# First two attention steps written out with own places for the weights, and the order of transposes in the expert loop

### Which function is being tuned?

```python
# attention: q, k, v (4, 8, 768, 64), chunks of 32 queries, 16 keys left and 8 right, 8 memory keys
scores = scale * np.matmul(q_c, k_full.transpose(0, 1, 3, 2))
a = np.exp(scores - np.max(scores, axis=-1, keepdims=True))
a = a / (np.sum(a, axis=-1, keepdims=True) + 1e-09)
out[:, :, c_start:c_end] = np.matmul(a, v_full)
# x: (3072, 512)
h = x @ w_in                                   # 512 -> 1024
e = np.exp(h - h_max)
solu = h * (e / (np.sum(e, axis=-1, keepdims=True) + 1e-09))
ln = (solu - mu) / np.sqrt(var + 1e-06) * g_ln
x = ln @ w_out                                 # 1024 -> 512
# experts
logits = x @ w_gate
e_idx = np.argmax(logits, axis=1)
gate_w = probs[np.arange(N), e_idx]
eom = 1.0 / (1.0 + np.exp(-(x @ w_output_gate)))
h = np.maximum(x[mask] @ w1[e], 0.0)           # 512 -> 1024
out[mask] = gate_w[mask, None] * eom[mask, e, None] * (h @ w2[e])
```

### What was edited?

The first steps of the first stage are written out for every engine, and the shared loop walk begins one step later. Each of the eight weight pieces has a place of its own (`weights0` to `weights7`, in the space of the first expert slot) in place of six shared staging places. `k` of the first two blocks and the four `w_in` pieces are issued on ScalarE's queue, the rest on SyncE's. The fold is done in two parts: four products of 32 columns each (one per quarter of the model dimension, in four column groups), copied by ScalarE, and a sum over the quarters by a selection matrix. Products wait for single weight pieces. In the tile loop the transposes of the next rows move behind five chunks of the output product, next to those of the relu. Declarations of semaphores and the layout of the constants are left out below.

```diff
--- before.py
+++ after.py
@@ -149,8 +151,11 @@
 
 
         slots = nc.alloc_sbuf_tensor_at("slots_hi_lo_0", [P, 2 * EW], F32R, offset=slot0)
-        wout_t = nc.alloc_sbuf_tensor_at("wout_t", [P, KD * DF], F32, offset=slot0)
-        gate_fold = nc.alloc_sbuf_tensor_at("gate_fold", [P, KF, 2 * E], F32, offset=slot0 + KD * DF * 4)
+        rs = Region(slot0, SLOT)
+        weights = [rs.take(f"weights{c}", [P, CH], F32) for c in range(EW // CH)]
+        wout_t = rs.take("wout_t", [P, KD * DF], F32)
+        fold_parts = rs.take("fold_parts", [P, DF], F32)
+        gate_fold = rs.take("gate_fold", [P, KF, 2 * E], F32)
         slots_b = nc.alloc_sbuf_tensor_at("slots_hi_lo_1", [P, 2 * EW], F32R, offset=slot1)
 
@@ -249,7 +243,8 @@
         y_ps = bank(4)
         y2_ps = [bank(n)[:, 0:YB] for n in (4, 5)]
         y_both = bank(4, 2).rearrange("p (b n) -> p b n", n=BANK)[:, :, 0:YB]
-        fold_ps = bank(5)[:, 0:KF * 2 * E]
+        parts_ps = bank(4, 2)
+        fold_ps = bank(4)[:, 0:KF * 2 * E]
         score_ps = bank(6, 2)
         tot_late_ps = bank(6)[:, NBLK * E:NBLK * E + E]
@@ -350,7 +347,7 @@
         def walk_a(eng, step):
 
 
-            for s in range(1, 4):
+            for s in range(2, 4):
                 step(At(0, s))
             with eng.Fori(2, NBLK // 2 - 1) as n:
@@ -420,27 +417,22 @@
                 sp.wait_ge(x2_s, b.i + 1)
                 sp.dma_start(x2_dram[bass.ds(b.i * P, P), :], x2[b.par][:, :]).then_inc(store_s[b.par], 16)
 
-            def load_weights(pieces):
-
-                for c in pieces:
-                    if c in STAGE_AFTER:
-                        sp.wait_ge(win_lo_s, STAGE_AFTER[c])
-                    sp.dma_start(stage[STAGE[c]][:, :], w_in[:, c * CH:(c + 1) * CH]).then_inc(stage_in[STAGE[c]], 16)
-
-
-            load_qk(At(0, 0))
+            def load_w_out(c):
+                sp.dma_start(weights[c][:, :], w_in[:, c * CH:(c + 1) * CH]).then_inc(weights_s[c], 16)
+
+
+            sp.dma_start(q_sb[0][:, :, :].rearrange("p a n -> p (a n)"), q_in[0, :, :]).then_inc(load_s[0], 16)
             sp.dma_start(consts_bf[:, :], const_bf_in).then_inc(mask_in_s, 16)
-            load_qk(At(0, 1))
-            load_weights(range(0, 2))
+            sp.dma_start(q_sb[1][:, :, :].rearrange("p a n -> p (a n)"), q_in[1, :, :]).then_inc(load_s[1], 16)
             sp.dma_start(consts[:, :], const_in).then_inc(const_in_s, 16)
             load_v(At(0, 0))
-            load_weights(range(2, 4))
-            load_v(At(0, 1))
             sp.dma_start(gates_w[:, :], gates_in).then_inc(late_in_s, 16)
             sp.dma_start(g_col[:, :], g_in).then_inc(late_in_s, 16)
-            load_weights(range(4, EW // CH))
+            for c in range(W1C // CH, EW // CH):
+                load_w_out(c)
+            load_v(At(0, 1))
+            load_qk(At(0, 2))
             sp.dma_start(wout_t[:, :], wout_t_in).then_inc(wout_t_s, 16)
-            load_qk(At(0, 2))
             load_v(At(0, 2))
 
             def step(s):
@@ -449,6 +441,7 @@
                     load_v(s + 2)
                 store(s + -1)
 
+            step(At(0, 1))
             walk_a(sp, step)
             store(At(0, NBLK - 2))
@@ -479,11 +472,14 @@
             pool.wait_ge(rstep_s, 4)
 
 
-            for c in range(W1C // CH):
-                staged(pool, c)
+            for c in (0, 1, 3):
+                pool.wait_ge(weights_s[c], 16)
                 pool.wait_ge(split_hi, c + 1)
-                nc.gpsimd.tensor_tensor(win_lo[:, c * CH:(c + 1) * CH], stage[STAGE[c]][:, :],
-                                        win_hi[:, c * CH:(c + 1) * CH].bitcast(F32), ALU.subtract).then_inc(win_lo_s, 1)
+                for m in range(2):
+                    at, half = c * CH + m * DM, slice(m * DM, (m + 1) * DM)
+                    last = nc.gpsimd.tensor_tensor(win_lo[:, at:at + DM], weights[c][:, half],
+                                                   win_hi[:, at:at + DM].bitcast(F32), ALU.subtract)
+                last.then_inc(win_lo_s[c], 1)
 
             def root(b):
@@ -517,9 +513,10 @@
                 nc.gpsimd.tensor_tensor(lo, stage[1][:, :], hi.bitcast(F32), ALU.subtract).then_inc(pool_hi, 1)
                 pool.wait_ge(pool_hi, c * 2 + 2)
 
-            pool.wait_ge(wout_lo_s, (EW - W1C) // CH)
             root(At(0, 0))
             root(At(0, 1))
+            pool.wait_ge(wout_lo_s, (EW - W1C) // CH)
+            pool.wait_ge(fold_lo_s, 1)
             with pool.Fori(1, 1 + EW // CH // 2) as n:
                 for m in range(2):
@@ -586,14 +583,14 @@
             def high_weights(pieces):
 
                 for c in pieces:
-                    staged(act, c)
+                    act.wait_ge(weights_s[c], 16)
@@ -640,6 +637,10 @@
                 at_least(act, logc_s, b.i - 1)
                 nc.scalar.activation(x2[b.par][:, :].rearrange("p (h n) -> p h n", h=2), y_both, ACT.Copy,
                                      scale=rstd[:, b.par:b.par + 1]).then_inc(x2_s, 1)
+
+            def copy_parts():
+                act.wait_ge(parts_ps_s, 1)
+                nc.scalar.activation(fold_parts[:, :], parts_ps, ACT.Copy).then_inc(parts_s, 1)
 
             def high_fold():
@@ -681,19 +682,37 @@
                 at_least(act, out_ps_s, t.i - 1)
                 nc.scalar.activation(rT_hi[t.par][:, :], turn_ps, ACT.Copy).then_inc(rthi_s, 1)
 
-            high_weights(range(0, 2))
+            def load_k(b):
+                act.dma_start(k_sb[b][:, :, :, :].rearrange("p a c n -> p (a c n)"), k_in[b, :, :]).then_inc(load_s[b], 16)
+
+            load_k(0)
+            load_k(1)
+            for c in range(W1C // CH):
+                act.dma_start(weights[c][:, :], w_in[:, c * CH:(c + 1) * CH]).then_inc(weights_s[c], 16)
+            high_weights(range(0, 1))
             exp_scores(At(0, 0))
-            high_weights(range(2, W1C // CH))
+            high_weights(range(1, 3))
             copy_probsT(At(0, 0))
             exp_scores(At(0, 1), prob_start)
             high_x(At(0, 0))
+            high_weights(range(3, 4))
+            act.wait_ge(late_in_s, 32)
+            high_weights(range(4, 6))
             copy_probsT(At(0, 1))
-            act.wait_ge(late_in_s, 32)
-            high_weights(range(W1C // CH, EW // CH))
+            high_weights(range(6, 7))
             high_x(At(0, 1))
             exp_h(At(0, 0))
+            copy_parts()
             square_u(At(0, 0))
+            high_u(At(0, 0))
+            high_weights(range(7, 8))
+            exp_scores(At(0, 2))
             high_fold()
+            copy_probsT(At(0, 2))
+            exp_h(At(0, 1))
+            high_x(At(0, 2))
+            square_u(At(0, 1))
+            scale_y(At(0, 0))
             walk_a(act, step)
             last = At(0, NBLK - 1)
@@ -746,25 +765,29 @@
         def _(dve):
             nc.vector.memset(ones_bf[:, :], 1.0).then_inc(const_s, 1)
 
-            def low_weights():
-
-                for c in range(W1C // CH, EW // CH):
-                    staged(dve, c)
-                    dve.wait_ge(split_hi, c + 1)
-                    for m in range(2):
-                        k = 2 * (c - W1C // CH) + m
-                        last = nc.vector.scalar_tensor_tensor(
-                            wout_lo[:, k * YW:k * YW + DM], stage[STAGE[c]][:, m * DM:(m + 1) * DM],
-                            g_col[:, k:k + 1], wout_hi[:, k * YW:k * YW + DM].bitcast(F32),
-                            ALU.mult, ALU.subtract)
-                    last.then_inc(wout_lo_s, 1)
+            def low_w_in(c):
+                dve.wait_ge(weights_s[c], 16)
+                dve.wait_ge(split_hi, c + 1)
+                nc.vector.tensor_tensor(win_lo[:, c * CH:(c + 1) * CH], weights[c][:, :],
+                                        win_hi[:, c * CH:(c + 1) * CH].bitcast(F32), ALU.subtract).then_inc(win_lo_s[c], 1)
+
+            def low_w_out(c):
+                dve.wait_ge(weights_s[c], 16)
+                dve.wait_ge(split_hi, c + 1)
+                for m in range(2):
+                    k = 2 * (c - W1C // CH) + m
+                    last = nc.vector.scalar_tensor_tensor(
+                        wout_lo[:, k * YW:k * YW + DM], weights[c][:, m * DM:(m + 1) * DM],
+                        g_col[:, k:k + 1], wout_hi[:, k * YW:k * YW + DM].bitcast(F32),
+                        ALU.mult, ALU.subtract)
+                last.then_inc(wout_lo_s, 1)
 
             def wide(ap, n):
                 return ap.unsqueeze(2).to_broadcast([P, ap.shape[1], n])
 
             masks = consts_bf[:, C_MASK:C_IOTA_BF].rearrange("p (a n) -> p a n", a=POS)
 
-            def softmax_a(b, pr=prob, ps=score_ps):
+            def add_mask(b, pr=prob, ps=score_ps):
 
                 dve.wait_ge(score_s, b.i + 1)
@@ -772,10 +795,17 @@
                 nc.vector.tensor_tensor(
                     pr[:, :, :], ps.rearrange("p (u n) -> p u n", u=NU)[:, :, 0:KEYS],
```

(96 more changed lines are left out.)

### What does the profiler show before the change?

The page is one execution under the profiler, slowest core; times in us unless marked ns, Lnnn a source line. Parts: engine busy times, 40 slices in busy tenths (PEclk is TensorE's granted clock), DMA queues, the critical chain, the costliest instruction groups (busy, mean ns, idle before and its releaser), DMA issues.

```text
span 769.5 us, 16591 instructions
## 1 busy us (share of the span) xinstructions
PE 738.9 (96%) x5512; PEld 644.5 (84%) x5513; DVE 444.2 (58%) x752; ACT 303.6 (39%) x466; POOL 186.0 (24%) x350
## 2 busy tenths in 40 slices
PE   2899999999999999999989999999999999999995
PEld 2799899989898998999878788888888888888884
DVE  4567678877867676767846736323646454544321
ACT  3424434444443444344325435224534444453220
POOL 4102435443321112112220312122121212212121
PEclk9989999999999999999999999999999999999998
DMA  9702442343223212312016444310535261601000
GB/s 290 275 0 71 145 146 97 96 160 127 69 81 124 69 69 89 117 69 69 29 43 236 163 154 152 129 55 23 177 113 205 94 243 54 245 23 46 22 27 21
DMA packets 22922, 84.98 MB, mean 110 GB/s; under 512 B 4078, under 2 KB 4334, under 8 KB 20976
## 3 DMA queue, kind: packets, MB, share of 16 engines
q1 hardware_dynamic: 16944, 67.66, 25.1%
q0 software_dynamic: 5952, 16.98, 7.1%
HBM read 73.74 MB, written 14.09 MB: 114 GB/s over the span
## 4 chain that ended last, share of the span: by engine, by line
PE 93%; DMA 3%; issue 1%; DVE 1%; POOL 1%; SPq 0%; DVEq 0%; ACT 0%; POOLq 0%; ACTq 0%
PE banks L1095 76%; PE banks L1240 3%; PE banks L1126 3%; PE banks L1145 3%; PE banks L1116 3%; PE banks L1108 2%; DMA k_sb<-k_win 2%; PE banks L1217 2%; PE banks L1167 1%; DMA stage<-w_both 1%; POOL win_lo L485 1%; SPq L409 0%; DVE uT_lo L793 0%; DVE he L804 0%; DVEq L395 0%
## 5 line engine op out<-in xcount | busy, mean ns | idle before, releaser
L1095 PE MATMUL banks<-slots_hi_lo,rT_hi 128*128 128x512 f32 x464 | 148.4, 401 | 0.2 <-issue 0.2
L1095 PE MATMUL banks<-slots_hi_lo,xsT_hi 128*128 128x512 f32 x464 | 124.5, 390 | 0.3 <-DVE xsT_lo L957 0.3
L1095 PEld LDWEIGHTS banks<-slots_hi_lo,xsT_hi 128*128 128x128 f32 x464 | 86.8, 188 | 18.6 <-issue 0.7
L1095 PEld LDWEIGHTS banks<-slots_hi_lo,rT_hi 128*128 128x128 f32 x464 | 83.1, 189 | 15.1 <-issue 0.4
L1095 PE MATMUL banks<-slots_hi_lo,rT_lo 128*128 128x512 f32 x232 | 90.8, 391 | 0.0
L556 POOL DMA_INDIRECT out<-ys,rows_out x29 | 30.1, 1039 | 238.5 <-DVE ys L1063 238.5
L1095 PE MATMUL banks<-wout_hi,uT_hi 128*128 128x264 f32 x384 | 82.7, 296 | 2.0 <-DVE uT_lo L793 2.0
L1055 DVE TENSOR_TENSOR slots_hi_lo<-raw_w,slots_hi_lo 128x1024 fp32r<-128x1024 f32 x56 | 65.0, 1223 | 27.5 <-ACT slots_hi_lo L724 27.5
L676 ACT ACTIVATE r_sb<-banks 128x1024 f32<-128x1024 f32 x29 | 29.7, 1026 | 123.9 <-PE banks L1095 123.9
L1095 PE MATMUL banks<-wout_hi,uT_lo 128*128 128x264 f32 x384 | 78.0, 285 | 0.0
L1095 PE MATMUL banks<-wout_lo,uT_hi 128*128 128x264 f32 x384 | 77.9, 284 | 0.0
(11 more groups left out here) (166 smaller groups left out, 1212.2 us busy)
## 6 DMA issues: line engine op xcount, KB each, us to landing
raw_w<-experts SPq DMA_DIRECT2D x14, 2048.0 KB, 7.3
k_sb<-k_win SPq DMA_DIRECT2D x24, 384.0 KB, 3.6
v_sb<-v_win SPq DMA_DIRECT2D x24, 384.0 KB, 4.8
x_rows<-x SPq DMA_DIRECT2D x24, 264.0 KB, 2.1
q_sb<-q_t SPq DMA_DIRECT2D x24, 256.0 KB, 2.7
stage<-experts POOLq DMA_DIRECT2D x8, 512.0 KB, 5.4
stage<-w_both SPq DMA_DIRECT2D x4, 512.0 KB, 7.0
wout_t<-w_out_t SPq DMA_DIRECT2D x1, 2048.0 KB, 13.0
```

The costliest lines, as they stand in the source:

```text
L1095: ins = mm(o, lhs, rhs(part, k, n), start=(k == first and lhs is not None and part == 0 and parts == (0, 1)), stop=(k == final and parts = ...
```

### How fast was the old version?

| what | value |
|---|---|
| median of three runs | 775.51 us (773.63 to 777.45) |
| profiled execution, its own time | 771.23 us |
| its span | 769.5 us |
| PE busy | 738.9 us, 96% |
| DVE, ACT, POOL busy | 444.2, 303.6, 186.0 us |
| PE share of the chain that ended last | 93% |
| DMA moved | 84.98 MB |
| DMA and PE busy, first 10 us | 0.82 of 16 engines; 3.12 us |
| DMA and PE busy, 10 to 20 us | 1.04 of 16 engines; 2.19 us |
| granted clock, 40 to 50 us | 0.66 of full |

### What was predicted before the run?

The prediction took TensorE to bound the kernel, busy 738.9 of 769.5 us. It summed 775.5 - 11 (start, fold, half pace) + 1.5 (softmax wait) + 0.5 (last tile) to about 767; predicted 767.0 us, range 763.0 to 771.5.

### Did it help?

Run time went down by 1.5%.

The changed kernel takes 761.84 us (median of four runs, 761.49 to 763.58); the kernel before took 776.48 us beside it (773.63 to 779.37). The measured ratio is 0.9847, with a 95% interval of 0.9812 to 0.9882: faster by 1.2 to 1.9%, 9 to 15 us. (It is not the quotient of these two medians, which is 0.981; against the 773.99 us that 20 later runs of before gave, the quotient is 0.984.) The median lies 1.2 us under the predicted range, and the ratio times the 775.51 us that the forecast started from is 763.6 us, at its lower edge.

The account below looks back on a forecast made before the run.

Parts of the forecast that it names:

- The start: Start of the kernel: first product near 21 us, saving 3.5 us, and no keys' wait for the third block, 1.8 us.
- The fold's work: Fold of the gates, 8.52 us before: quarters side by side 1.7 us, new sum 2.1 us, so 4.7 us saved.
- The clock: Product after the old fold: it runs at half pace, 6 matmuls in 2.75 us, worth up to 1 us.
- an earlier first product: Start: exponential near 10.5 us, two product chunks ahead of the second block's transposes; product near 21, not 24.70: 3.5 us.
- The keys' wait: Scores of the third block: they wait 1.8 us for keys behind all weights; loading these earlier saves 1.8 us.
- nearly all of TensorE's idle time in the first 25 us: TensorE over the whole kernel: busy 738.9 of 769.5 us, with nearly all it lacks in the first 25 us.
- keys and weight pieces from a second queue: Start: with one piece split ahead, issuing from a second queue helps bring the first exponential from 12.14 to near 10.5 us.
- The wait behind the shorter fold: After the fold: the old one hid the first hidden row's softmax, so about 1.5 us of waiting appears.
- The loop and the end: Tile loop: transposes put together give at most 0.5 us; the last tile's output waits an estimated 0.5 us more.
- The strongest way to the other side: Fold: quarters one after another, 5 us back, and VectorE's dense order holding the first output product some 7 us: about 779.

### Why the kernel became faster, and where the prediction was right or wrong

The main cause is the fold of the gates into `w_out`, old against new. With the old fold put back alone the changed kernel took 769.88 us; with the new fold it takes 761.84: 8.0 of the 12 to 14.6 us. The start (own places for the weight pieces, loads and splits in another order), with the order of the written-out steps, carries the other 4.1 us, shown by the same kernel against 773.99 us of the kernel before. The split depends on which part comes first: the new fold put alone into the kernel before gave 5.0 us (769.03 us), and the rest of the change then 7.2. So the fold alone gives about 5 us, the start alone about 4, and some 3 come only when both are there; each figure is uncertain by 1.5 to 2.5 us, the half width of its 95% interval. The tile loop's new order alone gave 0.9998 (0.9977 to 1.002), nothing measurable.

**The fold's work.** The forecast: four products of 32 columns each would run side by side in four column groups, 1.7 us, with 2.1 us for the sum, and 4.7 us would be saved against the old 8.52. The mechanism holds: 16 passes of 512 columns took 1.92 us, 0.12 each, when the pairs of 512-column passes in the products beside them start 0.46 us apart, 0.23 a pass, and 8 passes of 128 columns took 0.87 alone; the sum took 1.70. The Trainium skill, "TensorE: Matmul & The Clock Gate", Part 3 on packing small matmuls, describes matmuls at different tile positions running at the same time; the trace agrees, for column groups (1.92 us). But the 8.52 us was a mixture, and so were the 133 ns a pass by which the forecast priced the sum: part of it had already run at half clock. With the old fold in three pieces, 24 passes took 2.60 us at the full clock and 4.97 at half, so the whole is about 7 us of work (64 x 0.108), and 7 - 1.92 - 1.70 = 3.3 us of work is saved.

**The clock: the step that was mis-sized.** The forecast said that after the old fold the next product also runs at half pace, "worth up to 1 us". It measured 3.4 to 5.2 us. In all four profiled executions with the old fold (the kernel before, the one with only the loop changed, the changed one with the old fold whole and in pieces) the granted clock fell to 0.50 for 7 to 10 us during the fold or soon behind it, and the loss was 3.4, 5.2, 5.1 and 5.1 us. In all four with the new fold it was 1.00 throughout the first 76 us. The 3.4 us stood in the profile before: a granted clock of 0.66 from 40 to 50 us is (1 - 0.66) x 10 = 3.4 us. The forecast priced only six matmuls (2.75 us against half of 2.97, which is already 1.3 us and not 1) and left out the fold's own end, the transposes behind (1.35 against 0.87 us) and the fact that one execution shows one outcome. The clock fell although TensorE was listed as busy without a gap in these stretches (4.00 of 4 us). The Trainium skill, "TensorE: Matmul & The Clock Gate", Part 1, has "the default state is throttled, and activity releases the throttle". The traces agree with it as to a lower and a full level (0.50 and 1.00 of full speed), but here the lower one came with the engine listed as busy, and for this kernel the measurement decides. What in the old fold's work makes the clock fall (its 16-column outputs, its full 128x128 weights, or something else) wasn't tested. That an unbroken stretch is the reason was tested and fell: with the fold cut into three pieces between wide products the kernel took 769.91 us, as with one piece, and the clock fell too.

**The start.** Forecast: 3.5 us from an earlier first product (at 21 us) and 1.8 us from the keys of block 2. It brought 4.1 us by the medians against 5.3, and 2.8 in the profiled pair, by the start of the fold (35.47 us before, 32.67 after). The keys' wait is gone, about 1.9 us of these 2.8. The other part was counted too high: the first product started 2.3 us earlier in that pair, but 1.3 us of it is given back. The transposes of block 1's probabilities, which stood ahead of the product, now follow its first half (0.8 us): they were moved, not saved. And that half takes 0.5 us longer (4.62 us from 22.42 to 27.04, against 4.12 from 24.70 to 28.82), as more of it runs at the slow pace of the first microseconds. The forecast also has nearly all of TensorE's idle time in the first 25 us; it is 16.1 of 30.6 us, with 9.4 in the last 19.5. The first product started at 20.3 to 22.4 us in five profiled executions with the new start, at 24.7, 26.1 and 26.2 us in three with the old. One of the reasons given, keys and weight pieces from a second queue, is wrong: with all of them in one queue again, and the rest as changed, the kernel took 762.13 us, the same. What else makes the first product early was not taken apart further; it is one or more of the order of ScalarE's work (the exponential at 9.69 against 12.14 us, since it no longer waits for a second piece), the places of the pieces, the order of the loads, and how long VectorE's operations take ahead of it (last section).

**The wait behind the shorter fold.** Forecast 1.5 us, measured 0.54, since the written-out order puts the attention of block 1 and the scores of block 2 behind the product of block 0. With these put back ahead of its last two chunks the kernel took 764.64 us, 2.8 us more, and TensorE waited 2.12 us. The new fold with the old start had this wait too (2.12 us) and gained 5.0 us, not 8.0; 1.6 of the 3.0 us between them are this wait. So this order is part of what lets the short fold pay.

**The loop and the end.** Forecast at most 0.5 us gained and 0.5 us lost at the last tile. The loop gained 0.7 us over 25 tiles in the profiled pair. The last output product does wait 0.4 us more for `rT_lo`, but the end isn't on TensorE: the chain behind the ninth matmul at 746.85 us goes over VectorE's walk through the tiles that are empty, and from the end of the last-but-one output product to the end of the span it is 14.9 us before (754.57 to 769.5) and 15.1 after (746.85 to 761.9).

**The sum.** Forecast 8.5 us. The terms as measured: start 4.1, the fold's work 3.3, the clock about 5, less 0.5 for the wait: 12 us, against 12 to 14.6 by the medians. The direction and the fold's mechanism were right. The second queue was not a cause, the start's term was 1.2 us too large, the fold's work 1.4 too large, the wait 1.0 too large and the clock term some 4 us too small; that they partly cancel is luck, and the time still fell to the lower edge of the range. The strongest way to the other side, quarters one after another and a VectorE too dense, didn't come about: 1.92 us, and no wait over 0.54 us behind the fold.

Left open: the 1.5 us that a further fall of the clock costs at the passage into the expert stage (0.57 at 388 to 392 us in the profiled execution of the changed kernel) comes in three of eight profiled executions: two with the new fold, one with the old. No run tells what decides it.

### What carries over to other kernels?

A stretch of narrow float32 matmuls can cost more than its own time: look at the granted clock during it and behind it, and price the loss as the sum of (1 - clock) times the length, before pricing the work. Four products that each fill a quarter of the columns, side by side and with wide outputs, did the same work in half the time with the sum (3.6 against 6.9 us at the full clock), and the clock stayed up here. When a long filler is made short, look at once for what it covered, and put independent work in its place; and compare medians with the profiled execution's own time, since a single profile can be a lucky one (771.23 us where the kernel's medians are 774 to 776).

### What did the runs show of the hardware?

- The granted clock of TensorE fell to half with the engine listed busy for every microsecond: 0.50 from 36 to 44 us in the changed kernel with the old fold, while about the last third of its 64 passes of 16 columns and then wide products ran. With the fold in three pieces, 24 such passes took 2.60 us at the full clock and 4.97 at half.
- In the first microseconds the pace and the granted clock disagree: the stretches from 20 to 28 us are listed at 1.00 in the changed kernel, yet the first pairs of matmuls of its first product come 0.85 us apart and later ones 0.46.
- A small VectorE operation can take several times its usual time while GpSimd works. Timeline of the kernel before:

```profile
10.56 4.65 POOL L485 TENSOR_TENSOR win_lo<-stage,win_hi 128x1024 fp32r<-128x1024 f32 x2 [9.51 <-ACT win_hi L591]
...
13.99 1.25 DVE L785 TENSOR_SCALAR ssum<-ssum 128x8 f32<-128x8 f32 x1
...
51.94 0.17 DVE L785 TENSOR_SCALAR ssum<-ssum 128x8 f32<-128x8 f32 x1
```

  Eight elements per partition took 1.25 us and ended just as GpSimd's subtraction did (15.21 us); the same operation takes 0.17 us in block 2. In the changed kernel it is 1.25 us again, and the multiplication behind it 1.75 us against 0.96, 1.9 us together on the path to the first product (22.42 us). It is not so in every execution: in the changed kernel with the old fold they take 0.34 and 0.96 us, with GpSimd at work beside both, and the first product starts at 20.39 us:

```profile
12.13 0.34 DVE L814 TENSOR_SCALAR ssum<-ssum 128x8 f32<-128x8 f32 x1
```

  That GpSimd holds VectorE up is argued from the ends that coincide; no run kept GpSimd idle there.
